# Two four-byte constants allocated ahead of the moving operands of a fused attention and MLP kernel

## The chip, the cores and the metric

The kernel runs on one NeuronCore of one Trainium2 chip. The metric is device time in microseconds (us). Two runs of the kernel before took 1127.02 and 1127.03 us, median 1127.03.

## The reference

Eight heads of softmax weights over seven causal taps mix 8192 tokens of 192 features. Two MLPs follow, both 192 to 2048 to 192; the first has a squared ReLU, the second a gate.

```python
w = exp(weight_gen - max); w = w / (sum(w) + 1e-9)          # [2, 4096, 8, 7]
att[b, s, h] = sum_k w[b, s, h, k] * x_pad[b, s + k, h]      # 24 features per head
h = maximum(att @ w_in1, 0.0);  y = (h * h) @ w_out1
h = y @ w_in2;  g = h * clip(h + 3.0, 0.0, 6.0) / 6.0;  out = g @ w_out2
```

## The kernel before, in words

Each value that TensorE multiplies is split in two fp32r parts, a high one and a low one, and the products high by high, high by low and low by high are summed. The work is cut into 16 chunks of 512 tokens. Every chunk passes 8 steps in each MLP; a step makes 256 hidden features (two tiles of 128). TensorE interleaves the hidden sums of one step with the output sums of the step two before it.

- **TensorE.** `hidden_part` (L1131) multiplies columns of `win` (stationary, 128 columns) with the tokens `xt` (moving, 512 columns) into `h_ps`. `main_part` (L1141) and `rest_part` (L1149) multiply tiles of `wout` (stationary) with `hid_hi` or `hid_lo` (moving) into `y1_ps` and `y2_ps`. Each uses 64 of the 128 partitions. In the code `rows` is 1 for the upper half and 0 for the lower, and the two halves alternate in the queue, so that two matmuls are in the array at once. A step has 38 such matmuls, 19 for each half. Every one comes with a weight load of its own, for the same half. The last 20 large matmuls (`output_sums`, L1253 to L1263) use all 128 partitions.
- **ScalarE.** It takes the ReLU from PSUM into `hid` (L458; in the second MLP it adds the bias `three`), squares `hid`, and writes the high part `hid_hi` (L503).
- **VectorE.** It squares or gates `hid` (L820, L822), subtracts to get `hid_lo` (L831), and between these prepares the next chunk's attention (L657, L670).
- **SyncE's queue.** It loads inputs and weights, moves turned tokens through `by_feature`, and stores `outs` in small pieces (L368, L377), with one whole store at the end (L382). The first two chunks' inputs are loaded into `outs`, under the name `xwin_first`.
- **GpSimd.** It writes the constants at the start.

The order of all instructions is written out by hand. `sb(name, shape, dtype)` reserves the same bytes of each partition for a tensor, and the tensors lie one behind the other in the order of these calls. A tensor of one fp32 column takes 32 bytes of this space. All other tensors have a size that is a multiple of 128 bytes. The weights `win` and `wout` come first, then `stage`, the attention's tensors up to `prod`, then `xt`, `hid`, `hid_hi`, `hid_lo`, the `y` tensors, `outs` and `ident`; the constants `three` and `three_exp` stood last.

Of the kernel before, what the change touches and what calls it, by code (L numbers as in the profile page):

```python
# [18 lines left out]
def conv_mlp_kernel(nc: bass.Bass, x: bass.AP, weight_gen: bass.AP, w_in1: bass.AP, w_out1: bass.AP,  # L19
# [12 lines left out]
    P = 128  # L32
# [78 lines left out]
    with ctx:  # L111
        def sb(name, shape, dt=fp32):
            return ctx.enter_context(nc.sbuf_tensor(name, shape, dt))
# [21 lines left out]
        prod = sb("prod", [P, 2, J * D])  # L135


        xt = [sb(f"xt{n}", [P, 4, N], fp32r) for n in range(2)]
        hid = sb("hid", [P, 2, PAIR, N])
        hid_hi = sb("hid_hi", [P, 2, PAIR, N], fp32r)  # L140
# [14 lines left out]
        first_squares = prod[:, :, :].rearrange("p a n -> p (a n)")[:, 0:PAIR * N].rearrange("p (t n) -> p t n", t=PAIR)  # L155
        ones = y_main[:, 0:P]
        ident = sb("ident", [P, P])
        three = sb("three", [P, 1])
        three_exp = sb("three_exp", [P, 1])


        last_hi, last_lo = [[win[0][:, 2 * n + m, 0:PAIR * N].rearrange("p (t n) -> p t n", t=PAIR) for m in range(2)]
# [1255 lines left out]
```

## Time and profile before

| | |
|---|---|
| runs | 1127.02 and 1127.03 us |
| span of the profiled execution | 1125.2 us |
| PE (matmul) busy | 1119.4 us, 9940 instructions |
| PEld (weight load) busy | 1082.5 us, 9940 instructions |
| DVE (VectorE) busy | 906.8 us, 985 instructions |
| ACT (ScalarE) busy | 668.8 us, 747 instructions |
| mean granted TensorE clock | 1.000 of 2.4 GHz |
| DMA | 41.28 MB, q1 busy 13.9% of 16 engines |

The span goes from the first to the last instruction. The profiled execution's own time isn't listed apart from the two runs; these lie 1.8 us above its span. A matmul's time in the profile runs from its start to a modelled end, so neighbours overlap, and what a matmul costs is read from the starts.

### The profile page before, as it was taken

What the parts mean: (1) busy time and instruction counts of PE and PEld (TensorE: products, weight loads), DVE (VectorE), ACT (ScalarE), POOL (GpSimd) and SP (SyncE); (2) the same over time, 40 slices, a digit from 0 to 9 for tenths busy, and PEclk for the clock granted to TensorE, in tenths of its full rate; (3) what the DMA queues carried; (4) which work ended last, traced back from release to release, by engine and by line L of the source; (5) the groups of instructions that cost most, each with busy time, mean ns of one, the idle gap of its engine ahead of it and who ended that gap; (6) DMA issues with size and microseconds to landing.
All of it is one profiled execution on the core that took longest, in us unless ns stands there. A gap on an engine that the chain in (4) does not pass through costs nothing.

```text
span 1125.2 us, 25509 instructions
## 1 busy us (share of the span) xinstructions
PE 1119.4 (99%) x9940; PEld 1082.5 (96%) x9940; DVE 906.8 (81%) x985; ACT 668.8 (59%) x747; POOL 3.1 (0%) x10
## 2 busy tenths in 40 slices
PE   9999999999999999999999999999999999999998
PEld 8998999999999999999999999999999999999997
DVE  8788796987969789697887978879698797976665
ACT  7986556565565655645556555555655556456554
POOL 1000000000000000000000000000000000000000
PEclk9999999999999999999999999999999999999999
DMA  7221002020110201103020020200202002010001
GB/s 214 86 66 36 6 16 63 4 74 7 30 48 3 75 6 57 25 0 77 4 66 15 0 77 4 70 11 8 69 4 73 8 17 59 0 40 4 1 16 29
DMA packets 79302, 41.28 MB, mean 37 GB/s; under 512 B 56172, under 2 KB 72300, under 8 KB 79272
## 3 DMA queue, kind: packets, MB, share of 16 engines
q1 hardware_dynamic: 79144, 40.64, 13.9%
q8 instruction: 21, 0.34, 0.1%
q10 hardware_dynamic: 128, 0.22, 0.1%
q14 instruction: 9, 0.07, 0.0%
HBM read 29.42 MB, written 11.40 MB: 36 GB/s over the span
## 4 chain that ended last, share of the span: by engine, by line
PE 99%; DVE 0%; DMA 0%; ACT 0%; issue 0%; DVEq 0%
PE h_ps L1131 46%; PE y_ps L1141 31%; PE y_ps L1149 21%; PE h_ps L988 0%; DMA wraw<-in_weight_gen_dram 0%; PE y_ps L1099 0%; PE y_ps L988 0%; PE y_ps L1272 0%; PE h_ps L1099 0%; PE y_ps L1253 0%; DVE prod L721 0%; PE y_ps L1254 0%; PE y_ps L1259 0%; PE y_ps L1256 0%; PE h_ps L1089 0%
## 5 line engine op out<-in xcount | busy, mean ns | idle before, releaser
L1131 PE MATMUL h_ps<-xt,win 64*128 64x512 f32 x4552 | 1026.4, 386 | 0.0
L1131 PEld LDWEIGHTS h_ps<-xt,win 64*128 64x128 f32 x4552 | 801.3, 184 | 14.9
L1141 PE MATMUL y_ps<-hid_hi,wout 64*128 64x512 f32 x2032 | 542.5, 386 | 0.0
L503 ACT ACTIVATE hid_hi<-hid 128x1024 fp32r<-128x1024 f32 x240 | 254.7, 1061 | 328.9 <-DVE hid L822 166.0
L831 DVE TENSOR_TENSOR hid_lo<-hid,hid_hi 128x1024 fp32r<-128x1024 f32 x253 | 309.5, 1223 | 147.6 <-ACT hid_hi L503 141.5
L1141 PEld LDWEIGHTS y_ps<-hid_hi,wout 64*128 64x128 f32 x2032 | 373.3, 184 | 7.1 <-PE y_ps L1141 0.3
L1141 PE MATMUL y_ps<-hid_lo,wout 64*128 64x512 f32 x1016 | 311.6, 386 | 0.0
L1149 PE MATMUL y_ps<-hid_hi,wout 64*128 64x512 f32 x1016 | 311.4, 386 | 0.0
L1149 PE MATMUL y_ps<-hid_lo,wout 64*128 64x512 f32 x1016 | 311.3, 386 | 0.0
L1141 PEld LDWEIGHTS y_ps<-hid_lo,wout 64*128 64x128 f32 x1016 | 186.8, 184 | 4.0 <-DVE hid_lo L806 0.3
L1149 PEld LDWEIGHTS y_ps<-hid_hi,wout 64*128 64x128 f32 x1016 | 186.9, 184 | 3.7 <-PE y_ps L1149 0.3
L1149 PEld LDWEIGHTS y_ps<-hid_lo,wout 64*128 64x128 f32 x1016 | 186.9, 184 | 3.4
L822 DVE SCALAR_TENSOR_TENSOR hid<-hid,h_ps 128x1024 f32<-128x1024 f32 x128 | 155.8, 1217 | 31.4 <-ACT hid L458 31.1
L458 ACT ACTIVATE hid<-h_ps,three 128x1024 f32<-128x1024 f32 x128 | 142.8, 1115 | 62.7 <-PE h_ps L1131 60.4
L458 ACT ACTIVATE hid<-h_ps 128x1024 f32<-128x1024 f32 x126 | 129.0, 1024 | 45.2 <-PE h_ps L1131 44.8
L820 DVE TENSOR_TENSOR hid<-hid 128x1024 f32<-128x1024 f32 x114 | 139.5, 1223 | 18.4 <-ACT hid L458 17.5
L657 DVE TENSOR_TENSOR acc<-acc,prod 128x768 f32<-128x768 f32 x84 | 80.1, 954 | 0.6
L670 DVE TENSOR_TENSOR prod<-xwin,prob 128x768 f32<-128x768 f32 x84 | 80.0, 953 | 0.0
L670 DVE TENSOR_TENSOR acc<-xwin,prob 128x768 f32<-128x768 f32 x14 | 13.4, 958 | 1.6
L500 ACT ACTIVATE hid_hi<-hid 128x1024 fp32r<-128x1024 f32 x13 | 13.8, 1058 | 1.2
L492 ACT ACTIVATE hid<-hid 128x1024 f32<-128x1024 f32 x13 | 13.8, 1062 | 0.4
L840 DVE TENSOR_TENSOR xt<-y_main,xt 128x512 fp32r<-128x512 f32 x16 | 11.0, 685 | 2.4 <-ACT xt L534 2.4
(116 smaller groups left out, 358.1 us busy)
## 6 DMA issues: line engine op xcount, KB each, us to landing
xwin<-in_x_dram SPq DMA_DIRECT2D x14, 960.0 KB, 5.9
by_feature<-stage SPq DMA_DIRECT2D x52, 96.0 KB, 2.0
out_dram<-outs SPq DMA_DIRECT2D x240, 16.0 KB, 1.5
out_dram<-outs SPq DMA_DIRECT2D x240, 8.0 KB, 1.4
stage<-by_feature SPq DMA_DIRECT2D x13, 256.0 KB, 3.0
stage<-in_moe_w_out_dram SPq DMA_DIRECT2D x8, 384.0 KB, 3.6
stage<-in_moe_w_in_dram SPq DMA_DIRECT2D x8, 256.0 KB, 3.7
stage<-in_moe_w_in_dram SPq DMA_DIRECT2D x16, 128.0 KB, 3.7
```

Source lines behind the costliest of these rows:

```text
L458: act.activation(hid[:, slot], sums_of(g, slot), ACT.Relu, **bias).then_inc(relu_done, 1)
L492: act.activation(hid[:, slot], hid[:, slot], ACT.Square).then_inc(squared, 1)
L500: act.activation(hi, hid[:, slot], ACT.Copy).then_inc(hi_done, 1)
L503: act.activation(hi, hid[:, slot], ACT.Copy).then_inc(hi_done, 1)
L657: done(dve.tensor_tensor(acc[:, :], acc[:, :], prod[:, k % 2, :], ALU.add))
L670: done(dve.tensor_tensor(dst.rearrange("p (n g) -> p n g", g=GROUP), src.rearrange("p (n g) -> p n g", g=GROUP), probs_of[:, :, tap:tap + ...
L820: dve.tensor_tensor(h, h, h, ALU.mult).then_inc(gated, 1)
L822: dve.scalar_tensor_tensor(out=hid[:, slot], in0=hid[:, slot], scalar=6.0, in1=h_ps[:, slot], op0=ALU.min, op1=ALU.mult).then_inc(gated, 1)
L831: dve.tensor_tensor(lo, hid[:, slot], hi.bitcast(fp32), ALU.subtract).then_inc(lo_done, 1)
L1131: return pe.matmul(h_ps[:, s % 2, t, :], win[layer][r, wn, cols], src[r, xn, :], start=bool(rows) and n in (0, SHORT), stop=not rows and n ...
L1141: return pe.matmul(ps[:, 0, :], wout[layer][r, tile, w_cols], src, start=bool(rows) and s == 0 and n == 0, stop=not rows and s == STEPS - ...
L1149: return pe.matmul(ps[:, 1, :], wout[layer][r, PAIR * s + t, HI_LO_REST], src, start=bool(rows) and s == 0 and n == 0, stop=not rows and s ...
```

## The change

The two calls that reserve `three` and `three_exp` go from behind `ident` to a place between `prod` and `xt0`. Together they take 64 bytes. `win`, `wout`, `stage` and everything else up to `prod` keep their addresses. `xt`, `hid`, `hid_hi`, `hid_lo`, `y_main`, `y_rest`, `y_cross`, `outs` and `ident` lie 64 bytes higher in each partition.

```diff
         prod = sb("prod", [P, 2, J * D])
 
 
+        three = sb("three", [P, 1])
+        three_exp = sb("three_exp", [P, 1])
         xt = [sb(f"xt{n}", [P, 4, N], fp32r) for n in range(2)]
         hid = sb("hid", [P, 2, PAIR, N])
         hid_hi = sb("hid_hi", [P, 2, PAIR, N], fp32r)
...
         ones = y_main[:, 0:P]
         ident = sb("ident", [P, P])
-        three = sb("three", [P, 1])
-        three_exp = sb("three_exp", [P, 1])
```

The byte addresses within a partition, as built:

| tensor | before | after |
|---|---|---|
| win0, win1 | 16512, 49280 | the same |
| wout0, wout1 | 82048, 106624 | the same |
| prod | 162688 | the same |
| three, three_exp | 227200, 227232 | 168832, 168864 |
| xt0, xt1 | 168832, 177024 | 168896, 177088 |
| hid, hid_hi, hid_lo | 185216, 193408, 201600 | 185280, 193472, 201664 |
| y_main | 209792 | 209856 |
| outs | 215936 | 216000 |
| ident | 226688 | 226752 |

On all five engines the instructions, their order and their waits are the same before and after; only these addresses differ.

## Rows read from the trace of the kernel before

**Rows 1.** The page: span, and each engine's busy time, share and instructions.
```profile
span 1125.2 us, 25509 instructions
PE 1119.4 (99%) x9940; PEld 1082.5 (96%) x9940; DVE 906.8 (81%) x985; ACT 668.8 (59%) x747; POOL 3.1 (0%) x10
```

**Rows 2.** The page: the chain that ended last, by engine.
```profile
PE 99%; DVE 0%; DMA 0%; ACT 0%; issue 0%; DVEq 0%
```

**Rows 3.** Windows: stretch, busy time and instructions by engine, clock, DMA.
```profile
200.00:400.00 200.00, 200.00 (x1768) 194.71 (x1767) 166.85 (x179) 113.87 (x123) 0.00 (x0) 1.00 0.13 34
400.00:600.00 200.00, 200.00 (x1768) 194.72 (x1766) 166.45 (x178) 115.12 (x125) 0.00 (x0) 1.00 0.13 34
600.00:800.00 200.00, 200.00 (x1768) 194.71 (x1766) 167.06 (x180) 115.19 (x127) 0.00 (x0) 1.00 0.13 33
```

**Rows 4.** Groups by line and form, PE: shape, count, busy us, mean ns.
```profile
L1131 PE MATMUL h_ps<-xt,win 64*128 64x512 f32 x4552 | 1026.4, 386 | 0.0
L1141 PE MATMUL y_ps<-hid_hi,wout 64*128 64x512 f32 x2032 | 542.5, 386 | 0.0
L1149 PE MATMUL y_ps<-hid_lo,wout 64*128 64x512 f32 x1016 | 311.3, 386 | 0.0
L988 PE MATMUL h_ps<-xt,win 64*128 64x512 f32 x36 | 7.1, 418 | 0.1
```

**Rows 5.** Timeline, 599.6 to 604 us: start us, us, engine, line, tiles.
```profile
600.08 0.39 PE L1149 MATMUL y_ps<-hid_hi,wout 64*128 64x512 f32 x1
600.09 0.18 PEld L1149 LDWEIGHTS y_ps<-hid_hi,wout 64*128 64x128 f32 x1
600.12 0.39 PE L1131 MATMUL h_ps<-xt,win 64*128 64x512 f32 x1
600.31 0.39 PE L1149 MATMUL y_ps<-hid_hi,wout 64*128 64x512 f32 x1
...
603.93 0.39 PE L1141 MATMUL y_ps<-hid_lo,wout 64*128 64x512 f32 x1
```

**Rows 6.** Timeline of PE, 24.9 to 26.1 us, one half's matmuls.
```profile
24.94 0.39 PE L1141 MATMUL y_ps<-hid_hi,wout 64*128 64x512 f32 x1
...
26.10 0.39 PE L1141 MATMUL y_ps<-hid_lo,wout 64*128 64x512 f32 x1
```

**Rows 7.** Timeline of PE, 1115 to 1120 us: the matmuls over 128 partitions.
```profile
1115.72 0.40 PE L1254 MATMUL y_ps<-win,wout 128*128 128x512 f32 x1
1115.96 0.39 PE L1253 MATMUL y_ps<-win,wout 128*128 128x512 f32 x1
...
1117.79 0.39 PE L1253 MATMUL y_ps<-win,wout 128*128 128x512 f32 x1
...
1119.60 0.61 PE L1263 MATMUL y_ps<-win,wout 128*128 128x512 f32 x2
```

**Rows 8.** Tile hid_lo and line L465: count, duration ns min/median/max, starts, shapes.
```profile
L1141 PE MATMUL y_ps<-hid_lo,wout x1016: 386/386/496, 19.7 to 1114.1; 64*128 64x512 f32 x170
L831 DVE TENSOR_TENSOR hid_lo<-hid,hid_hi x253: 1208/1225/1228, 22.3 to 1108.2; 128x1024 fp32r<-128x1024 f32 x127
L806 DVE TENSOR_TENSOR hid_lo<-prod,hid_hi x1: 1225/1225/1225, 18.4 to 18.4; 128x1024 fp32r<-128x1024 f32 x1
L465 ACT ACTIVATE hid<-outs,prob x16: 297/299/314, 6.0 to 9.1; 128x24 f32<-128x24 f32 x16
```

**Rows 9.** Timelines around one chunk's stores and around the end.
```profile
180.64 7.78 SPq L377 DMA_DIRECT2D out_dram<-outs  x16
196.87 0.59 ACT L552 ACTIVATE outs<-y_ps 128x512 f32<-128x512 f32 x1
1115.58 2.31 SPq L377 DMA_DIRECT2D out_dram<-outs  x5
1119.80 0.59 ACT L548 ACTIVATE outs<-y_ps 64x512 f32<-64x512 f32 x1 [3.00 <-PE y_ps L1259]
1122.48 0.35 SPq L382 DMA_DIRECT2D out_dram<-outs  x1
```

**Rows 10.** Line L368: time from issue to landing.
```profile
DMA to landing us min/median/max: 1.4/1.5/2.3
```

## The prediction

> **What bounds the kernel now.** I read the page's engine line first. PE is busy 1119.4 of 1125.2 us; DVE, the next compute engine, has 81% [rows 1]. A busy PE says little, since modelled ends overlap, so the chain of waits comes next: 99% of it is PE [rows 2]. Then the windows, to see whether PE runs evenly: three stretches of 200 us each hold exactly 1768 matmuls at a granted clock of 1.00, the upper level of 2.4 GHz, while DVE does 166.5 to 167.1 us and ACT 113.9 to 115.2 us of work beside them [rows 3]. Nothing that the other engines do shows in PE's count. TensorE's own pace is the kernel.
>
> That pace stands in the starts, not in the durations. Two halves of the array alternate, so a half's pace is the distance from one of its matmuls to its next. From 600.08 to 603.93 us one half starts 18 matmuls, so 17 spacings in 3.85 us: 226.5 ns each. The windows give the same: 200 us / (1768 / 2) = 226.2 ns [rows 3, 5]. 512 columns at one a cycle of 2.4 GHz are 213.3 ns. So each spacing holds some 13 ns that isn't streaming. The weight load of the half's next matmul starts 0.01 us after the current matmul [rows 5]: in every matmul, at the same short distance, a read of a weight tile runs beside the read of the moving tile in the same partitions. Those two addresses are what the change moves against each other.
>
> The count: 9632 matmuls of L1131, L1141 and L1149 (4552 + 2032 + 3 x 1016, of which three rows stand here), 56 more of the first and last steps (L988 has 36 in the row shown and 18 more, L1211 has 2), so 9688 in two halves, 4844 spacings, and 20 matmuls over all partitions: 4864 spacings [rows 4]. At 226.5 ns they are 1102 us. The other 23 us are the start, the transposes and the tail.
>
> **What the change does, part by part.**
>
> No instruction, wait or byte moved is added or removed. The change has no direct term, only a possible change of rate. Whatever the relative address is worth is multiplied by 4864: 1 ns on a spacing is 4.9 us, and 2% of the time (22.5 us, about what a measurement of this kernel tells from no change) is 4.6 ns.
>
> *The moving reads against the weight reads.* All weight and moving tiles start at multiples of 512 bytes from their tensors' starts, and these starts are alike modulo 128 before. So the trace has no large matmul at another relative alignment, and the price can only be bounded. Below: if the whole 13.2 ns (226.5 - 213.3) were a collision that 64 bytes dissolve, 4864 x 13.2 = 64 us less. Above: the worst lasting spacing that this kernel shows. In the start, where the halves haven't found their places against each other, one half takes 5 spacings from 24.94 to 26.10 us, 232 ns each [rows 6]. That is 5.5 ns more, and 4864 x 5.5 = 27 us.
>
> I take 0, and this is the choice on which the forecast rests. Reads that collide by the low bits of an address would have to show wherever two streams with drifting distances meet. They don't. 4864 spacings pass beside DVE and ACT streams that start at all moments against them, reading and writing the very tensors `hid_hi` and `hid_lo` that PE reads, and the count per window doesn't change by one [rows 3]. Seen from VectorE it is the same: 253 subtractions into `hid_lo` take 1208 to 1228 ns, and one whose first input lies in another tensor (`prod`) takes 1225, their median [rows 8]. ScalarE's 16 scaled copies start at steps of 96 bytes, so at four different places within 128 bytes, and take 297 to 314 ns, with 299 the median [rows 8]. So SBUF as this trace shows it serves streams without regard to each other's place. The 13 ns then belong to changing weights or to the matmul itself. The last 20 matmuls support this: only one matmul is in the array at a time there, over all partitions, moving from `win0`, and they settle at the same pace: 8 spacings from 1117.79 to 1119.60 us, 226 ns [rows 7]. Against me: that same pace is first 240 ns (1115.72 to 1115.96) and then shrinks [rows 6, 7]. Something in PE does depend on when two of its own streams meet. This is what gives the rivals their chances.
>
> *VectorE and ScalarE.* `hid`, `hid_hi`, `hid_lo` and `xt` move together; only pairs such as `acc` against `xt` change. By the rows just named I take 0. If they slowed, their cover is PE: DVE has 33 of 200 us free [rows 3], so a DVE that is 10% slower stays hidden.
>
> *The stores.* `outs` moves, so the 32-partition pieces that go to DRAM start 64 bytes later. In a chunk the last of them is issued at 188.42 us (180.64 + 7.78), lands some 1.5 us later, and ScalarE's write over `outs` comes at 196.87: 7 us to spare [rows 9, 10]. At the end the issues stop at 1117.89 and the landing, at 1119.4, is still 0.4 us ahead of ScalarE's copy, which waits for the last sums [rows 9, 10]. The last store, issued at 1122.48, is bare. Landings of one store's form spread from 1.4 to 2.3 us [rows 10], so I bound the tail from -0.1 to +0.9 us, and the input loads into `outs` at the start by the same. I take 0, nearest the median.
>
> The Trainium skill speaks against the change here. DMA: Bandwidth & Descriptors, section How a descriptor splits into AXI transactions, says that a transaction must start at a 256-byte boundary, and that bytes ahead of the start are fetched for nothing. The 128-byte pieces start at 0 and 128 modulo 256 before, at 64 and 192 after: estimated from that page, 6 beats a piece on average become 8. Even if all of a landing grew by a third, 1.5 us would become 2.0, which stays under the 7 us above; the sum by that rule would be at most 1 us more, all at the tail.
>
> *The bias.* `three` is read from another address, still 128 modulo 256: 0.
>
> Sum: the profiled span 1125.2 + 0, and 1.8 us around it as now, so **1127.0 us**, level with the median of the two runs (1127.03).
>
> **The rivals.**
>
> *A collision dissolves (faster).* For it: the 13 ns exist, the weight load always starts at the same short distance from its neighbour, and a constant distance is just what would make a fixed address offset matter in every matmul. Against it: the absence of any such effect between engines. If it dissolves entirely, 1127 - 64 = 1063 us; if half, 1095. DVE would follow: it needs 167 of 200 us [rows 3], and PE's 6% leave it 188. It counts as faster from 4.6 ns on. The page TensorE: Matmul & The Clock Gate of the Trainium skill, section Wait — 56ns, not 53.3ns?, gives 215.7 ns for N = 512 back to back; by that the reserve would be 10.8 ns and the time some 1074 us.
>
> *A collision is made (slower).* The same mechanism the other way: 64 bytes put the weight load's reads on the moving reads' places, and the settled pace is lost for the one that PE has while the halves slide against each other. Price 232 - 226.5 = 5.5 ns, so 1127 + 27 = 1154 us. For it: [rows 6, 7] show that slower pace in this very kernel. Against it: it always dies out within some ten matmuls, so PE finds its own distance, and could again. It decides above 4.6 ns a spacing.
>
> *PE settles a cycle or so elsewhere.* One to three cycles of 2.4 GHz (0.4 to 1.3 ns) either way, 2 to 6 us: 1121 to 1133.
>
> *The change does nothing at all to addresses.* Excluded by the table of addresses.
>
> **How the numbers follow.** No change beyond 2 us: 0.73. Small resettling: 0.08. Dissolved collision: 0.11. New collision: 0.08. The forecast is the first case's time. Its own range is 1126 to 1129, from the bounds on both ends of the tail and the start; taking in the small resettling gives 1121 to 1133, which holds 8 in 10. The far cases lie outside, 0.19 together. Faster by over 2%: 0.11. Slower by over 2%: 0.08. Within 2%: 0.81.
>
> **What would show it.** In the changed kernel's windows from 200 to 800 us, 1768 matmuls in each stretch mean that the pace held. 1850 or more would mean a dissolved collision, about 1725 a new one, and 1765 or 1771 the small one. The timeline in the middle should have 17 spacings in 3.85 us again, the weight load again 0.01 us behind the matmul of its half. VectorE's subtractions should keep their 1225 ns, ScalarE's copies theirs, and the stores' landing its 1.5 us; a landing near 2 us would make the alignment rule right and my 0 wrong, at no cost to the time. The forecast fails if the spacing moves by 2 ns or more: then SBUF reads within TensorE do depend on where they start against each other, and the argument from the other engines doesn't carry over.

## The result and the profile after

The changed kernel takes 1137.45 us (1137.43 and 1137.46), the kernel before 1127.03: 10.4 us more, a ratio of 1.0092 with a 95% interval of 1.0075 to 1.0110. It is slower, clear of the measurement's noise though under 2%, and the forecast of 1127.0 with its range up to 1133 missed it. Times in this document are medians, and in one kernel, the one below in which only `y`, `outs` and `ident` move, two of ten executions took 4038 and 4657 us, at the full clock and from a cause that no trace shows; its ratio leaves them out.

The page of the changed kernel has the same instructions in a longer span; DVE's and ACT's busy times are those of before to within 0.8 us [rows 1].

```profile
span 1135.7 us, 25509 instructions
PE 1129.0 (99%) x9940; PEld 1120.2 (99%) x9940; DVE 907.6 (80%) x985; ACT 669.0 (59%) x747; POOL 3.1 (0%) x10
```

The windows show where the 10.5 us of span went: nowhere in particular. Each stretch of 200 us holds 1750 or 1751 matmuls where it held 1768 [rows 3], at the same granted clock of 1.00. PEld, the weight loads, is now busy 200.00 of 200 us and was 194.7, but that isn't the cost: a run below that loses nothing has 200.00 too. Columns: stretch, busy time and instructions of PE, PEld, DVE, ACT and POOL, clock, DMA share, GB/s.

```profile
200.00:400.00 200.00, 200.00 (x1751) 200.00 (x1749) 165.55 (x177) 112.01 (x120) 0.00 (x0) 1.00 0.14 34
400.00:600.00 200.00, 200.00 (x1750) 200.00 (x1748) 165.56 (x179) 114.77 (x125) 0.00 (x0) 1.00 0.13 33
600.00:800.00 200.00, 200.00 (x1750) 200.00 (x1749) 165.30 (x177) 112.97 (x122) 0.00 (x0) 1.00 0.12 29
```

The timeline of the changed kernel's TensorE, one half's matmuls (start us, us, engine, line, tiles), shows how:

```profile
600.02 0.39 PE L1141 MATMUL y_ps<-hid_hi,wout 64*128 64x512 f32 x1
...
600.24 0.39 PE L1141 MATMUL y_ps<-hid_hi,wout 64*128 64x512 f32 x1
...
600.47 0.39 PE L1141 MATMUL y_ps<-hid_hi,wout 64*128 64x512 f32 x1
...
600.70 0.39 PE L1141 MATMUL y_ps<-hid_lo,wout 64*128 64x512 f32 x1
...
603.68 0.39 PE L1131 MATMUL h_ps<-xt,win 64*128 64x512 f32 x1
```

From 600.02 to 603.68 us are 16 spacings, 229 ns each, where 226.5 stood before [rows 5]. The starts, read one by one from 200 to 1000 us, give the finer picture: before, every spacing is 226 or 227 ns, mean 226.67, which is 544 cycles of 2.4 GHz. After, they go round in threes, about 226, 229 and 232 ns, mean 228.89, 549.3 cycles. 2.22 ns times 4844 spacings of the halves is 10.8 us, enough for the whole difference.

The changed kernel holds its own control: the last 20 large matmuls read `win0` and `wout`, which did not move. Timeline of their settled part:

```profile
1128.25 0.39 PE L1253 MATMUL y_ps<-win,wout 128*128 128x512 f32 x1
1128.48 0.39 PE L1254 MATMUL y_ps<-win,wout 128*128 128x512 f32 x1
...
1130.06 0.61 PE L1263 MATMUL y_ps<-win,wout 128*128 128x512 f32 x2
```

8 spacings in 1.81 us: 226 ns, as in [rows 7]. In one kernel, matmuls with a moved tile come every 228.9 ns and those with unmoved tiles alone every 226.

The other steps stayed. Tile `hid_lo` and line L368 after (count, ns min/median/max; issue to landing):

```profile
L831 DVE TENSOR_TENSOR hid_lo<-hid,hid_hi x253: 1210/1225/1229, 22.4 to 1118.6; 128x1024 fp32r<-128x1024 f32 x127
```
```profile
DMA to landing us min/median/max: 1.4/1.5/2.3
```

### The profile page after: what moved, and what is told of

It is laid out like the page before. It is cut to its first block, busy times and chain, and to the rows that moved or that the text cites. A ratio compares the mean times of both kernels' runs of the same rounds, so it can differ in the third digit from the quotient of the medians.

```text
span 1135.7 us, 25509 instructions
## 1 busy us (share of the span) xinstructions
PE 1129.0 (99%) x9940; PEld 1120.2 (99%) x9940; DVE 907.6 (80%) x985; ACT 669.0 (59%) x747; POOL 3.1 (0%) x10
## 4 chain that ended last, share of the span: by engine, by line
PE 98%; DMA 0%; SPq 0%; ACT 0%; issue 0%; DVE 0%; DVEq 0%
PE h_ps L1131 46%; PE y_ps L1141 31%; PE y_ps L1149 21%; DMA stage<-in_moe_w_in_dram 0%; PE h_ps L988 0%; SPq L316 0%; PE y_ps L988 0%; PE y_ps L1272 0%; SPq L324 0%; PE y_ps L1253 0%; PE y_ps L1259 0%; PE y_ps L1256 0%; PE y_ps L1254 0%; ACT win L444 0%; ACT outs L550 0%
## 5 line engine op out<-in xcount | busy, mean ns | idle before, releaser
L1131 PE MATMUL h_ps<-xt,win 64*128 64x512 f32 x4552 | 1038.0, 388 | 0.0
L458 ACT ACTIVATE hid<-h_ps,three 128x1024 f32<-128x1024 f32 x128 | 142.8, 1115 | 68.7 <-PE h_ps L1131 67.4
```

Of the source, the lines that this page charges most:

```text
L458: act.activation(hid[:, slot], sums_of(g, slot), ACT.Relu, **bias).then_inc(relu_done, 1)
L1131: return pe.matmul(h_ps[:, s % 2, t, :], win[layer][r, wn, cols], src[r, xn, :], start=bool(rows) and n in (0, SHORT), stop=not rows and n ...
```

## The experiments

Every kernel but the last is the kernel before with the edit shown. Where the edit adds `three` and `three_exp` somewhere, their two lines behind `ident` are gone, as the first diff shows and the others leave out. "Distance" is how far the moving tiles lie behind the weight tiles modulo 256 bytes, 0 before the change and 64 with it (`win0` starts at 16512, `wout0` at 82048, `xt0` at 168832: all three are 128 modulo 256).

**Which addresses count.** Three runs put the two constants elsewhere. Ahead of the weights, so that everything moves together:

```diff
+        three = sb("three", [P, 1])
+        three_exp = sb("three_exp", [P, 1])
         win = [sb(f"win{n}", [P, 4, FF], fp32r) for n in range(2)]
...
-        three = sb("three", [P, 1])
-        three_exp = sb("three_exp", [P, 1])
```

> The two constants lie ahead of win0, so weights and moving operands all lie 64 bytes higher and keep their distance. Theory A (the distance between the weight tile and the moving tile, modulo some period, sets TensorE's pace): back to the pace of the kernel before, 1768 matmuls in 200 us, 1127 us. Theory B (the absolute address of the moving tiles sets it): 1750 or 1751 matmuls in 200 us and 1137.4 us, as in the changed kernel.

Measured 1127.10 us beside 1127.09 for the kernel before, ratio 1.0000 (0.9991 to 1.0010). All moving tiles have the very addresses that they have in the changed kernel, down to the byte, and nothing is lost. The absolute address of the moving tiles is out; their distance from the weights is in.

Between `xt` and `hid`:

```diff
         xt = [sb(f"xt{n}", [P, 4, N], fp32r) for n in range(2)]
+        three = sb("three", [P, 1])
+        three_exp = sb("three_exp", [P, 1])
         hid = sb("hid", [P, 2, PAIR, N])
```

> The two constants lie between xt1 and hid: xt keeps its place, hid_hi and hid_lo (the moving operands of the output sums) move by 64 bytes, and y, outs and ident with them. Theory A with each matmul paying for its own moving tile: 20 of the 38 matmuls of a step are moved, so 20/38 of 10.4 us, 5.5 us more: 1132.5 us. If the two halves of the array must both run at the pace of the slower one, the cost is more than in proportion, up to 1137.4 us. If only xt matters: 1127 us.

Measured 1143.57 us, ratio 1.0145 (1.0128 to 1.0162): a miss, and over the most that I had allowed. Half the tiles moved cost 16.5 us, all of them 10.4. This is taken up below.

Between `hid_lo` and `y_main`:

```diff
         hid_lo = sb("hid_lo", [P, 2, PAIR, N], fp32r)
+        three = sb("three", [P, 1])
+        three_exp = sb("three_exp", [P, 1])
 
         y_main = sb("y_main", [P, N])
```

> The two constants lie between hid_lo and y_main: xt, hid, hid_hi and hid_lo keep their places, and only y, outs and ident move by 64 bytes. Theory A: no large matmul reads these, so 1127 us and 1768 matmuls in 200 us. Rival C (the stores from outs or VectorE's and ScalarE's work on the moved tensors cost the 10 us): some part of 10.4 us remains here, up to 1137.4 us.

Measured 1127.10 us, ratio 1.0001 (0.9990 to 1.0011). `outs` and `ident` have here the changed kernel's addresses. The stores, the loads into `outs` and the transposes cost nothing by their place.

**How the cost goes with the distance.** Unused tensors of 32 bytes ahead of `xt0`, with k = 4, 1, 6, 8 and 14:

```diff
+        pads = [sb(f"pad{n}", [P, 1]) for n in range(k)]
         xt = [sb(f"xt{n}", [P, 4, N], fp32r) for n in range(2)]
```

> 128 bytes of unused space lie ahead of xt0; everything from xt0 on moves by 128 bytes, twice the distance of the change. Theory A with a period of 64 bytes is out already; with a period of 128 bytes the time is 1127 us again. With a longer period (256 or 512 bytes) it is another time, 1130 us or more, or less than 1127 us if the distance of the kernel before wasn't the best. Theory D (any move away from equal low bits costs the same): 1137 us.

> 32 unused bytes ahead of xt0. The series so far: distance 0 gives 1127.1 us (226.67 ns a spacing), 64 gives 1137.4 (228.89 ns), 128 gives 1158.2 (233.31 ns). Theory A with a smooth growth: between 1127 and 1137 us, some 1131. If the unit of collision is 64 bytes: 1127 or 1137 us exactly.

> 192 unused bytes ahead of xt0. If the period is 256 bytes and the two directions are alike: the time of 64 bytes, 1137 us. If the two directions differ: another time, which may be under 1127 us, since then some distance could have fewer collisions than the kernel before. If the cost goes on growing with the distance: over 1158 us.

> 256 unused bytes ahead of xt0. If the period is 256 bytes or less: 1127 us and 1768 matmuls in 200 us. If it is 512 bytes or more: another time, 1158 us or more by a growing cost.

> 448 unused bytes ahead of xt0, which is 64 bytes less than 512. All weight tiles start at multiples of 512 bytes from their tensor's start, so with any period that divides 512 this is the distance -64. If the cost depends on the size of the distance alone: 1137 us. If it has a direction: 1127 us or less, the only way in which this series can beat the kernel before.

| distance in bytes | time | spacing from the starts |
|---|---|---|
| 0 (before) | 1127.0 us | 226.67 ns, 544.0 cycles |
| 32 | 1158.6 | 233.33, 560.0 |
| 64 (the change) | 1137.5 | 228.89, 549.3 |
| 128 | 1158.2 | 233.31, 559.9 |
| 192 | 1158.6 | 233.33, 560.0 |
| 256 | 1127.1 | 226.67, 544.0 |
| 448 | 1159.0 | 233.33, 560.0 |

The time with 128 bytes is from four executions (ratio 1.0276, 1.0259 to 1.0294); those with 32, 192, 256 and 448 are from one each, beside one of the kernel before at 1127.56 us. One window of each of the runs with 128, 32 and 256 bytes, in this order:

```profile
200.00:400.00 200.00, 200.00 (x1717) 186.45 (x1717) 163.65 (x176) 112.18 (x121) 0.00 (x0) 1.00 0.13 34
```
```profile
200.00:400.00 200.00, 200.00 (x1718) 200.00 (x1716) 163.76 (x175) 111.90 (x121) 0.00 (x0) 1.00 0.13 34
```
```profile
200.00:400.00 200.00, 200.00 (x1768) 200.00 (x1766) 166.78 (x179) 113.89 (x123) 0.00 (x0) 1.00 0.13 34
```

The period is 256 bytes: 256 is as good as 0, and 448 is 192. Neither growth with the distance nor a mirror image holds (32 costs three times what 64 does, and 192 isn't 64). My expectations of 1131 us for 32 bytes and of 1137 for 192 and 448 missed. The change has picked the cheapest of the four wrong distances measured in the kernel; the usual price is 31 us, 2.8%.

The same distance made from the other side, by moving the weights 64 bytes and the moving tiles 256:

```diff
+        three = sb("three", [P, 1])
+        three_exp = sb("three_exp", [P, 1])
         win = [sb(f"win{n}", [P, 4, FF], fp32r) for n in range(2)]
...
+        pads = [sb(f"pad{n}", [P, 1]) for n in range(6)]
         xt = [sb(f"xt{n}", [P, 4, N], fp32r) for n in range(2)]
```

> The two constants lie ahead of win0 and 192 unused bytes ahead of xt0: the weights move by 64 bytes, the moving tiles by 256, so they lie 192 bytes behind the weights modulo 256. Theory A: the time of the run with 192 bytes, 1158.6 us and 233.3 ns a spacing. If moving the moving tiles off their place is what costs (they keep it modulo 256 here): 1127 us.

Measured 1158.36 us in a single execution, 233.33 ns. The moving tiles are at their old place modulo 256 and the cost is that of distance 192.

**Does it need the kernel around it?** Bursts of matmuls behind the last transposes, one line for each; results unused. The first kind over all partitions, the second in two halves:

```python
for n in range(36): pe.matmul(h_ps[0:128, 0, n % 2, 0:512], wout[0][:, n % FT, 0:128], win[0][:, n % 3, 16:528], start=True, stop=True)
for n in range(48): pe.matmul(h_ps[0:128, 0, n % 2, 0:512], wout[0][(U, V)[n % 2], n % FT, 0:128], win[0][(U, V)[n % 2], n % 3, 16:528], start=True, stop=True, tile_position=((REST, 0)[n % 2], 0))
```

> The kernel before with 26 bursts of matmuls added behind its last transposes, whose results nobody reads: 17 bursts of 36 over all partitions, the moving tile 0, 16, ... 256 bytes behind the weight tile modulo 256, then 9 of 48 in two halves, in steps of 32 bytes. Only the spacings within a burst are read. Theory A (distance modulo 256 sets the pace, whatever else the kernel does): in two halves 226.7 ns at 0 and 256, 228.9 at 64, 233.3 at 32, 128 and 192, and the same in one stream over all partitions. If the other engines or the order of the steps are part of the cause, the bursts, which run alone, keep 226.7 ns at every distance. If the floor of 512 columns can be reached at some distance, one burst shows less than 226.7 ns.

Timeline of the bursts, each a row: start us, us, line, count. L1399 has 48 bytes, L1400 64, L1401 80, L1411 240, L1412 256; in halves, L1414 has 32, L1415 64, L1416 96.

```profile
1146.64 8.56 PE L1399 MATMUL h_ps<-win,wout 128*128 128x512 f32 x36
1155.04 8.42 PE L1400 MATMUL h_ps<-win,wout 128*128 128x512 f32 x36
1163.29 8.47 PE L1401 MATMUL h_ps<-win,wout 128*128 128x512 f32 x36
...
1247.14 8.33 PE L1411 MATMUL h_ps<-win,wout 128*128 128x512 f32 x36
1255.31 8.36 PE L1412 MATMUL h_ps<-win,wout 128*128 128x512 f32 x36
...
1269.17 5.77 PE L1414 MATMUL h_ps<-win,wout 64*128 64x512 f32 x48
1274.77 5.67 PE L1415 MATMUL h_ps<-win,wout 64*128 64x512 f32 x48
1280.28 5.77 PE L1416 MATMUL h_ps<-win,wout 64*128 64x512 f32 x48
```

From one burst's start to the next, over its matmuls: 48 bytes (1155.04 - 1146.64) / 36 = 233.3 ns, 64 bytes 229.2, 240 bytes 226.9; in halves, 32 bytes 5.60 / 24 = 233.3 ns and 64 bytes 5.51 / 24 = 229.6, with the first few unsettled. The last 24 spacings of each burst: 226.67 ns at 0, 240 and 256, 228.9 at 64, 231.1 to 234.7 at all the others. VectorE and ScalarE do nothing meanwhile (busy 0.00 from 1130 to 1260 us). So the effect is TensorE's own. It needs no other engine, no second half and no particular order of steps, and none of these distances has less than 226.67 ns.

**What follows what.** The complement of the run with only `hid` moved: `xt` alone at 64 bytes, reserved last.

```diff
-        xt = [sb(f"xt{n}", [P, 4, N], fp32r) for n in range(2)]
         hid = sb("hid", [P, 2, PAIR, N])
...
         three = sb("three", [P, 1])
         three_exp = sb("three_exp", [P, 1])
+        xt = [sb(f"xt{n}", [P, 4, N], fp32r) for n in range(2)]
```

> xt alone lies 64 bytes off: hid, hid_hi, hid_lo, y, outs and ident are reserved ahead of it (at distances that are multiples of 256 bytes from where they were), then the two constants, then xt. The other way round from the run in which xt stayed and hid_hi and hid_lo moved (1143.6 us). If each matmul pays for its own moving tile: 18/38 of 10.4 us more, 1132 us. If what costs is that moving tiles of two different offsets follow each other in a half: as in that run, some 1143 us, more than with all of them moved.

Measured 1148.37 us in a single execution, 231.23 ns. Both partial moves cost more than the whole. A second set of bursts, all over 128 partitions, asks which tiles must agree. It writes the offsets in elements, for instance own pair alike and every step different:

```python
for n in range(48): pe.matmul(h_ps[0:128, 0, n % 2, 0:512], wout[0][:, n % FT, (16 * (n % 2)):(16 * (n % 2)) + 128], win[0][:, n % 3, (16 * (n % 2)):(16 * (n % 2)) + 512], start=True, stop=True)
```

> The kernel before with 34 bursts of 48 matmuls over all partitions behind its last transposes. Theory A: weight and moving tile moved alike (both by 64 or 128 bytes) keep 226.7 ns. What happens with tiles whose distances alternate tells which pair of reads meets: if it is a matmul's moving read with the NEXT matmul's weight load, then a burst whose next weight tile always lies like the current moving tile keeps 226.7 ns, and one whose own weight tile lies like it does not; if it is the own pair, the other way round; if every step from one moving offset to another costs, both are slower. Weight tiles of 64 and 32 columns: if the 32 cycles over 512 are the weight read's (one for every 4 columns), they fall to 16 and 8, spacings of 220.0 and 216.7 ns; if they belong to the matmul, they stay. Moving tiles of 256 and 384 columns: the 32 cycles stay if they belong to the weight read, 120.0 and 173.3 ns. Distances of 4 to 12 bytes and of 232 to 252 show how wide the good place is, and whether any has less than 226.7 ns.

Timeline: L1397 has both tiles moved by 64 bytes. L1403 alternates 0 and 64, own pair alike, and L1404 alternates them with the next weight tile like the current moving tile. L1407 has 64 weight columns at distance 0. L1412 and L1413 have 256 moving columns at distances 0 and 64. The rows between (L1398, L1405, L1408, L1414) stand here for their starts, where the burst before them ends.

```profile
1132.70 11.08 PE L1397 MATMUL h_ps<-win,wout 128*128 128x512 f32 x48
1143.62 11.08 PE L1398 MATMUL h_ps<-win,wout 128*128 128x512 f32 x48
...
1199.17 11.29 PE L1403 MATMUL h_ps<-win,wout 128*128 128x512 f32 x48
1210.30 11.28 PE L1404 MATMUL h_ps<-win,wout 128*128 128x512 f32 x48
1221.42 11.12 PE L1405 MATMUL h_ps<-win,wout 128*128 128x512 f32 x48
...
1243.42 11.20 PE L1407 MATMUL h_ps<-win,wout 128*64 128x512 f32 x48
1254.46 11.16 PE L1408 MATMUL h_ps<-win,wout 128*64 128x512 f32 x48
...
1298.66 5.92 PE L1412 MATMUL h_ps<-win,wout 128*128 128x256 f32 x48
1304.41 5.82 PE L1413 MATMUL h_ps<-win,wout 128*128 128x256 f32 x48
1310.07 5.86 PE L1414 MATMUL h_ps<-win,wout 128*128 128x256 f32 x48
```

Both moved alike: 10.92 / 48 = 227.5 ns with the settling, 226.67 in the last 24. Both ways of alternating: 11.13 and 11.12 / 48, 231.8 ns. So neither the own pair nor the current moving tile with the next weights is enough by itself: a burst whose places change from matmul to matmul pays. How much it pays goes with the step: alternating between 0 and 128 bytes, own pair alike (L1405), takes 228.3 ns. At distance 0 a spacing is 32 cycles longer than its columns (544 against 512). The expectation that a narrower weight tile shortens these 32 cycles fell: 64 weight columns take 11.04 / 48 = 230.0 ns and 32 settle at about 231.7, more and not less. A shorter moving tile leaves them: 256 moving columns at distance 0 take 5.75 / 48 = 119.8 ns, 288 cycles, and 384 take 173.3, 416 cycles. What they are spent on isn't shown. And the good place isn't the same for all shapes: with 256 moving columns the distance of 64 is better, 5.66 / 48 = 117.9 ns, and with 64 weight columns too (L1408, 228.3 ns in the last 24 spacings against 230.0).

The last bursts of this run, again 128 weight and 512 moving columns, go in steps of 4 bytes, which shows how sharp the good place is. L1425 has 232 bytes, L1426 236, L1427 244, L1428 248, L1429 252:

```profile
1421.15 11.38 PE L1425 MATMUL h_ps<-win,wout 128*128 128x512 f32 x48
1432.36 11.05 PE L1426 MATMUL h_ps<-win,wout 128*128 128x512 f32 x48
1443.25 11.68 PE L1427 MATMUL h_ps<-win,wout 128*128 128x512 f32 x48
1454.76 11.21 PE L1428 MATMUL h_ps<-win,wout 128*128 128x512 f32 x48
1465.81 11.05 PE L1429 MATMUL h_ps<-win,wout 128*128 128x512 f32 x48
```

From start to start, 232 bytes take 11.21 / 48 = 233.5 ns, 236 bytes 226.9, 244 bytes 239.8 and 248 bytes 230.2; 252 bytes settle at 226.67 in the last 24. On the other side 4 bytes settle at 236.7 ns, 8 at 233.3 and 12 at 228.9. So the good place isn't a range around 0: 4 bytes too many cost 10 ns, 4 too few nothing. 512 and 768 bytes settle at 226.67 ns, as the period asks.

In the kernel itself, own pairs alike at two different places, `win` with `xt` at 0 and `wout` with `hid` at 64:

```diff
+        three = sb("three", [P, 1])
+        three_exp = sb("three_exp", [P, 1])
         wout = [sb(f"wout{n}", [P, FT, 2 * D], fp32r) for n in range(2)]
...
+        pads = [sb(f"pad{n}", [P, 1]) for n in range(6)]
         xt = [sb(f"xt{n}", [P, 4, N], fp32r) for n in range(2)]
+        more = [sb(f"more{n}", [P, 1]) for n in range(2)]
         hid = sb("hid", [P, 2, PAIR, N])
```

> win and xt keep their places modulo 256, wout and hid, hid_hi, hid_lo lie 64 bytes further, so within every matmul weight tile and moving tile lie alike, but a half changes from one place to the other between hidden sums and output sums. If a matmul's own two tiles are all that counts: 1127.1 us. If what follows what in a half counts too, as in the alternating bursts (231.7 ns a spacing where every step changes, own pair alike): over 1127 us; the runs with only hid or only xt moved gave 1143.6 and 1148.4, so some 1140 us.

Measured 1143.46 us, ratio 1.0146 (1.0129 to 1.0163), 230.17 ns: the same time as with `hid` alone moved, though here each matmul's own two tiles agree. An agreeing own pair isn't enough in the kernel either. Every run of the kernel that kept 226.67 ns has all its weight and moving tiles alike modulo 256.

**The change without its cost.** The last kernel is the changed one, with `pads` of 6 x 32 bytes behind the constants:

```diff
         three_exp = sb("three_exp", [P, 1])
+        pads = [sb(f"pad{n}", [P, 1]) for n in range(6)]
         xt = [sb(f"xt{n}", [P, 4, N], fp32r) for n in range(2)]
```

> The changed kernel with 192 unused bytes behind its two constants, so that every moving tile lies 256 bytes from its old place. Theory A: the change's whole cost is gone, 1127.1 us and 1768 matmuls in 200 us. If the constants' new place had a part in it: over 1127 us.

Measured 1127.05 us beside 1127.09, ratio 0.9999 (0.9989 to 1.0009). The constants' new place has no part in it. As no distance in the bursts goes below 226.67 ns at this shape, nothing here beats the kernel before.

## Why the prediction was wrong

- **What bounds the kernel: right.** TensorE's spacing is the time, and each ns of it is worth 4.9 us. 2.22 ns came, and 10.4 us. The prediction's own sign of failure, a spacing that moves by 2 ns or more, is what the trace shows.
- **The failed step is "I take 0"** for the moving reads against the weight reads. Its argument went from streams of different engines, which indeed show no sign of minding each other's place (VectorE's subtraction kept 1225 ns in the changed kernel), to two reads of one engine. That doesn't carry over. What the runs show in its place is 2.22 ns on each spacing at 64 bytes, and 6.7 at 32, 128 and 192. A hint was in my own rows: the spacings that shrink towards 226 ns while TensorE settles [rows 6, 7]. The bursts show the same shrinking while VectorE and ScalarE stand still (L1412, 256 bytes: 233, 236, 224, 231, 236, 228, 232, 231 ns, then 226 or 227), so it is TensorE's own, and I let it set chances only. The other half of the argument, that `win0` against `wout` settles at the same 226 ns [rows 7], was no test: that pair too has distance 0. I had written that all starts are alike modulo 128; they are alike modulo 256, which is the period that the runs found, so the trace before had the one good alignment and nothing beside it.
- **The rival "a collision is made" came nearest**, with a chance of 0.08: a lasting slower pace from the address alone. That two reads collide is not shown. It was also mis-sized. I priced it by the unsettled spacings, 5.5 ns. At the change's distance it is 2.2 ns, between the small resettling (at most 1.3 ns) and this price; at the other distances run in the kernel it is 6.7 ns, which is more than the upper bound that I took from the trace. A transient isn't a bound for a steady state at another alignment.
- **Against me, rightly held:** TensorE did find a new settled pace, as I said it could, but a slower one, in a cycle of three.
- **A collision dissolves: no.** 226.67 ns is the best of the 26 bursts over 16-byte and 32-byte steps of distance, and of those in steps of 4 bytes. The 13 ns above 512 columns stay, at 256 and 384 columns too. The figure of 215.7 ns from the Trainium skill's page TensorE: Matmul & The Clock Gate, section Wait — 56ns, not 53.3ns?, was reached at no distance; here every matmul has a weight load of its own.
- **Stores, VectorE, ScalarE, bias: right at 0**, shown by the run in which only `y`, `outs` and `ident` moved (1127.10 us), and for VectorE and ScalarE by their busy times in the changed kernel, 0.8 and 0.2 us more in all. The rule on 256-byte boundaries from the Trainium skill's page DMA: Bandwidth & Descriptors, section How a descriptor splits into AXI transactions, isn't visible: landings stayed at 1.4/1.5/2.3 us [rows 10].
- **The widths.** I gave 0.73 to within 2 us of no change, for a quantity of which the trace had one alignment only. With 1 ns worth 4.9 us and bounds of -64 and +27 us, the range should have reached further up. And I took 22.5 us as about what a measurement tells from no change; the interval on the result is 2 us either side.

## What to carry to other kernels

Where TensorE's spacing is the kernel's time and its matmuls are of this shape (fp32r, 128 weight columns, 512 moving columns), keep all weight tiles and moving tiles that follow each other at the same place modulo 256 bytes within a partition, and reserve small tensors last or pad them to 256. For another shape measure first: at 256 moving columns, and at 64 weight columns, a distance of 64 bytes was better than 0. Check it by the number of matmuls in a 200 us window, which followed each of these costs (1768, 1750, 1741, 1733, 1717). If a harmless edit that adds or moves a small tensor costs 1 to 3%, look at the addresses before anything else. When a trace has only one value of a quantity, its price there says nothing of the price elsewhere: measure a burst of each value, which costs one run for twenty.

## What the runs showed that I had not expected

- A spacing of 512 fp32r columns goes from 226.67 ns at distance 0 to 228.89 at 64, 233.3 at 32, 128 and 192, and in bursts up to 240.0 ns at a distance of 244 bytes, with a period of 256 bytes. The page SBUF — State Buffer of the Trainium skill says, in section SBUF: two separate sides, that PE never waits on anyone. Towards other engines the windows agree (1768 matmuls in every stretch beside a busy VectorE). Of TensorE's own two reads they show that their places against each other count, and not whether one waits for the other.
- The distance alone doesn't always fix the pace. At 240 bytes a burst that came after one at 224 settled at 226.67 ns, and in the other set one that came after a burst at 768 (0 modulo 256) at 233.33. The two also ran in different kernels, on different chips and with 36 and 48 matmuls; that what ran before decides it is one reading, and not shown. Each of the 4-byte steps was run once, in one order, and bears the same doubt.
- Why TensorE behaves so isn't settled. That the weight load and the moving read wait for each other is one guess, that the start of a read has to fit its address another; no run separates them, and none leaves the weight load out. Neither is shown.
